# Attention, expert MLP and tanh MLP in one kernel: operand sums and low halves moved from GpSimd to VectorE in bundled operations, with narrow attend tiles

## The edit

The weight sums and low halves of the quads move from POOL to DVE, in the middle of DVE's work for the quad before; POOL has no work in the quads any more. The seven high copies (ACT) and the seven low differences become three operations each, of 256, 1,024 and 512 elements a partition; the sums stay four operations. On ACT the copies of products 1 and 2 and the first three hidden parts now stand ahead of most of the high copies. Attend reads a 64-row tile of the packed values for each head instead of a zero-padded 128-row tile, so that the padded buffers, their clearing and their copies go. In the tanh MLP's first three tiles the eviction of the transposed blocks moves from after slice 2 to after slice 1, on ACT and DVE. For quad 0 the same operations are placed among the last steps of the first group (DVE: sums at step GROUP_STEPS - 5, low halves at GROUP_STEPS - 2).

```diff
@@ buffers
-        OPERAND_OF = {0: A11, 5: A12, 6: A22}
+        OPERANDS = [(slice(0, 1), quad_up_raw[:, 0:2, 0:P].unsqueeze(1)),
+                    (slice(1, 5), op_sum[:, 1:5]),
+                    (slice(5, 7), quad_up_raw[:, 2:4, :].rearrange("p d (n f) -> p n d f", n=2))]
-        pp_flat = sb("pp_flat", "acc", 2 * qk, [P, 2, P])
+        pp = [sb(f"pp{i}", "hidden", o + (2 + i) * ppb, [P, 2, P]) for i in range(2)]
-        ppz = [sb("ppz0", "x", x_bytes + 2 * row_bytes + b3, [P, PAIRS, P]),
-               sb("ppz1", "hidden", o + 2 * ppb, [P, PAIRS, P])]
@@ POOL: the sums and low halves of the operands
-            def operand_sum(q, n, in0, in1, op, first=False):
-                if not first:
-                    pool.wait_ge(product_done, PRODUCTS * q + (n + 1 - PRODUCTS))
-                nc.gpsimd.tensor_tensor(out=op_sum[:, n], in0=in0, in1=in1, op=op).then_inc(op_summed, 1)
-            def operand_low(q, n):
-                from_ = OPERAND_OF[n] if n in OPERAND_OF else op_sum[:, n]
-                pool.wait_ge(op_high, PRODUCTS * q + n + 1)
-                nc.gpsimd.tensor_tensor(out=op_lo[:, n], in0=from_, in1=op_hi[:, n].bitcast(F32),
-                                        op=ALU.subtract).then_inc(op_low, 1)
...
-            with pool.Fori(1, ALL_QUADS) as q:
-                operands(q)
@@ PE: attend
-                pe.wait_ge(ppz_ready, 2 * (b + 1))
...
-                                          ppz[b % 2][:, pair, :], a2T[n % 2][:, g, :], start=True, stop=True)
+                                          pp[b % 2][64 * hh:64 * hh + 64, g, :],
+                                          a2T[n % 2][64 * hh:64 * hh + 64, g, :], start=True, stop=True)
@@ ACT: the copies into ppz are gone
-            def spread_pp(b):
...
@@ ACT: high halves of the operands
-                if n in OPERAND_OF:
+                which, from_ = OPERANDS[n]
+                if n == 1:
+                    act.wait_ge(op_summed, COMBOS * (q + 1))
+                else:
                     act.wait_ge(quad_up_loaded, 16 * (q + 1))
...
+                    act.wait_ge(product_done, PRODUCTS * (q - 1) + which.stop)
+                nc.scalar.activation(op_hi[:, which], from_, ACT.Copy).then_inc(op_high, 1)
@@ ACT: quad
                 quad_down_round(q, 1)
+                copy_product(q, 1, 3)
                 next_high(0)
-                copy_product(q, 1, 3)
+                copy_product(q, 2, 1)
+                part_high(q, 0, 1, C)
+                part_high(q, 1, 3, DD)
+                part_high(q, 2, 0, A)
                 next_high(1)
-                copy_product(q, 2, 1)
-                next_high(2)
-                part_high(q, 0, 1, C)
-                next_high(3)
-                part_high(q, 1, 3, DD)
-                next_high(4)
-                part_high(q, 2, 0, A)
-                next_high(5)
                 if chunk > 0 and TURN_QUAD <= h < TURN_QUAD + CHUNK_BLOCKS:
                     block_high((chunk - 1) * CHUNK_BLOCKS + h - TURN_QUAD)
                 part_high(q, 3, 2, B)
-                next_high(6)
+                next_high(2)
@@ ACT and DVE: ffn_tile
-                    if turning and f == 2 and tile < FFN_TURNS:
+                    if turning and f == 1 and tile < FFN_TURNS:
@@ DVE: form_pp
-                else:
-                    dve.wait_ge(ppz_ready, 2 * b)
...
-                        out=pp_flat[:, g, :], in0=bank[:, PP_BANK[min(b, 1)][g], 0:P],
+                        out=pp[b % 2][:, g, :], in0=bank[:, PP_BANK[min(b, 1)][g], 0:P],
@@ DVE: the new functions
+            def operand_sum(q, n):
+                if q > 0:
+                    dve.wait_ge(product_done, PRODUCTS * (q - 1) + n + 1)
+                if n == 1:
+                    dve.wait_ge(quad_up_loaded, 16 * (q + 1))
+                    ins = nc.vector.tensor_tensor(op_sum[:, 1], A21, A22, ALU.add)
+                if n == 2:
+                    dve.wait_ge(op_summed, COMBOS * q + 1)
+                    ins = nc.vector.tensor_tensor(op_sum[:, 2], op_sum[:, 1], A11, ALU.subtract)
+                if n == 3:
+                    dve.wait_ge(op_summed, COMBOS * q + 2)
+                    ins = nc.vector.tensor_tensor(op_sum[:, 3], A12, op_sum[:, 2], ALU.subtract)
+                if n == 4:
+                    ins = nc.vector.tensor_tensor(op_sum[:, 4], A11, A21, ALU.subtract)
+                ins.then_inc(op_summed, 1)
+            def operand_low(q, n):
+                which, from_ = OPERANDS[n]
+                dve.wait_ge(op_high, 3 * q + n + 1)
+                nc.vector.tensor_tensor(op_lo[:, which], from_, op_hi[:, which].bitcast(F32),
+                                        ALU.subtract).then_inc(op_low, which.stop - which.start)
@@ DVE: quad
+                next_sum(1)
                 add_copy(q, 3, 0, C, 1, C)
+                next_sum(2)
+                next_sum(3)
                 add_copy(q, 4, 1, B, 3, DD)
                 part_low(q, 0, 1, C)
+                next_sum(4)
                 add_copy(q, 5, 2, A, 0, A)
                 part_low(q, 1, 3, DD)
                 part_low(q, 2, 0, A)
...
                 part_low(q, 3, 2, B)
+                if q + 1 < ALL_QUADS:
+                    for n in range(3):
+                        operand_low(q + 1, n)
                 if chunk + 1 < TOKEN_CHUNKS:
                     for n in T_QUADS.get(h, ()):
                         t_combine(chunk + 1, n)
```

More of the change, by code:

```diff
@@ L181, in build_program @@
               sb("vS1", "acc", ALL_BLOCKS * D * 4 - vb, [P, KEY_CHUNKS + 1, D])]
-        pp_flat = sb("pp_flat", "acc", 2 * qk, [P, 2, P])
-        assert 2 * qk + 2 * P * 4 <= ALL_BLOCKS * D * 4 - vb
         o = 2 * qk
@@ L251, in build_program @@
         pads_ready = sem("pads_ready")
-        ppz_zeroed = sem("ppz_zeroed")
         p_ready = sem("p_ready")
@@ L265, in build_program @@
         ppt_ready = sem("ppt_ready")
-        ppz_ready = sem("ppz_ready")
         s2_done = sem("s2_done")
@@ L462, in _ @@
                                     pattern=[[-1, P]], channel_multiplier=1).then_inc(ident_ready, 1)
-            nc.gpsimd.memset(ppz[0][:], 0.0)
-            nc.gpsimd.memset(ppz[1][:], 0.0).then_inc(ppz_zeroed, 1)
             staged = stage + early_rows
@@ L577, in turn_packed @@
                     mm = nc.tensor.transpose(bank[:, PPT_BANK[min(b, 1)], 256 + g * P:256 + (g + 1) * P],
-                                             pp_flat[:, g, :], ident[:])
+                                             pp[b % 2][:, g, :], ident[:])
                 mm.then_inc(pp_turned, 1)
@@ L956, in attention_stage @@
                     copy_a1T(b)
-                if i == 4:
-                    spread_pp(b)
                 if i == 5:
@@ L995, in _ @@
             copy_a1T(0)
-            spread_pp(0)
             exp2(0, 0)
@@ L1020, in operand_high @@
             def operand_high(q, n):
-                if n in OPERAND_OF:
+                which, from_ = OPERANDS[n]
+                if n == 1:
+                    act.wait_ge(op_summed, COMBOS * (q + 1))
+                else:
                     act.wait_ge(quad_up_loaded, 16 * (q + 1))
-                    from_ = OPERAND_OF[n]
-                else:
-                    act.wait_ge(op_summed, COMBOS * q + n)
-                    from_ = op_sum[:, n]
                 if q > 0:
-                    act.wait_ge(product_done, PRODUCTS * (q - 1) + n + 1)
-                nc.scalar.activation(op_hi[:, n], from_, ACT.Copy).then_inc(op_high, 1)
+                    act.wait_ge(product_done, PRODUCTS * (q - 1) + which.stop)
+                nc.scalar.activation(op_hi[:, which], from_, ACT.Copy).then_inc(op_high, 1)
             for step in range(GROUP_STEPS):
@@ L1043, in _ @@
                 if step == GROUP_STEPS - 3:
-                    for n in range(PRODUCTS):
+                    for n in range(3):
                         operand_high(0, n)
@@ L1368, in t_combine, with dve_group0_step @@
                 ins.then_inc(t_step, 1)
-            for step in range(GROUP_STEPS):
+            def dve_group0_step(step):
                 if step % SLICES == 1 and step > SLICES:
@@ L1394, in _ @@
                         t_combine(0, n)
+                if step == GROUP_STEPS - 5:
+                    for n in range(1, 5):
+                        operand_sum(0, n)
+                if step == GROUP_STEPS - 2:
+                    for n in range(3):
+                        operand_low(0, n)
+            def operand_sum(q, n):
[18 more added lines that the diff above has]
+                                        ALU.subtract).then_inc(op_low, which.stop - which.start)
+            for step in range(GROUP_STEPS):
+                dve_group0_step(step)
             first_sums(TILES - 1)
@@ L1438, in quad, with next_sum @@
                 quad_down_rest(q, 1)
+                def next_sum(n):
+                    if q + 1 < ALL_QUADS:
+                        operand_sum(q + 1, n)
+                next_sum(1)
```

(3 more changed lines are left out.)

## The computation

```python
def sm_attn(qq, kk, vv):
    s = scale * np.matmul(qq, kk.transpose(0, 1, 3, 2))
    s = s - np.max(s, axis=-1, keepdims=True)
    a = np.exp(s)
    a = a / (np.sum(a, axis=-1, keepdims=True) + 1e-09)
    return np.matmul(a, vv)
# batch 4, heads 8, seq 576, head_dim 64, 32 packed queries p; everything f32
p_packed = sm_attn(p, k, v)
x = sm_attn(q, p_packed, p_packed)               # -> 2304 tokens x 512
# 4 experts of width 1024, weighted by normalised domain_probs
pr = domain_probs / (domain_probs.sum(-1, keepdims=True) + 1e-09)
for e in range(4):
    out += pr[:, e:e + 1] * (np.maximum(x @ w1[e], 0.0) @ w2[e])
# then an MLP of width 2048
h = out @ w_in
return (h - np.tanh(h)) @ w_out
```

## The kernel as it stood

| | before |
|---|---|
| time, median of 3 runs | 1276.83 us |
| profiled execution: time, span | 1277.25 us, 1275.0 us |
| PE busy | 1249.8 us (98%) |
| DVE busy | 850.0 us (67%) |
| ACT busy | 539.7 us (42%) |
| POOL busy | 393.5 us (31%) |
| DVE busy in 400 to 600 us (quads) | 136.04 of 200 us |
| PE's wait at L758 for DVE x_lo L1400 | 8.2 us in 3 waits, longest 2.8 |
| attend matmuls (L622), busy | 18.0 us, 96 records |

### Profiler output for the unedited kernel

How to read it: one execution, slowest core, us unless ns; L and a number is a source line. 1 busy time by engine, 2 the same in 40 slices (tenths; PEclk the granted TensorE clock), 3 DMA queues, 4 the chain that set the end, 5 groups by cost and what they waited for, 6 DMA issues and landing times.

```text
span 1275.0 us, 18958 instructions
## 1 busy us (share of the span) xinstructions
PE 1249.8 (98%) x6343; PEld 1082.6 (85%) x6343; DVE 850.0 (67%) x1409; ACT 539.7 (42%) x1167; POOL 393.5 (31%) x479
## 2 busy tenths in 40 slices
PE   8999999999999999999999999999899999999998
PEld 6988998888888888888888888887678888888887
DVE  6645586777555677755556666556667777777767
ACT  3323244444444444444444444434444354454434
POOL 2100045666555555655555555520000000000000
PEclk9999999999999999999999999999999999999999
DMA  7321012222222222112222222210000100000011
GB/s 299 111 75 71 1 34 66 66 66 66 66 66 66 67 67 66 67 66 66 74 78 71 75 83 67 66 49 17 17 17 17 33 16 17 25 8 1 33 66 49
DMA packets 20485, 74.37 MB, mean 58 GB/s; under 512 B 2256, under 2 KB 2256, under 8 KB 19024
## 3 DMA queue, kind: packets, MB, share of 16 engines
q1 hardware_dynamic: 20432, 73.71, 16.9%
HBM read 68.98 MB, written 4.72 MB: 58 GB/s over the span
## 4 chain that ended last, share of the span: by engine, by line
PE 42%; POOL 24%; issue 16%; DMA 11%; DVE 4%; POOLq 2%; ACT 1%; SPq 0%; DVEq 0%
POOL op_lo L486 13%; POOL op_sum L480 11%; DMA quad_up_raw<-quad_up 11%; PE bank L758 5%; PE bank L759 5%; PE bank L760 5%; PE bank L750 4%; PE bank L748 4%; PE bank L749 4%; PE bank L622 1%; PE bank L687 1%; PE bank L703 1%; PE bank L689 1%; PE bank L688 1%; PE bank L591 1%
## 5 line engine op out<-in xcount | busy, mean ns | idle before, releaser
L1456 DVE SCALAR_TENSOR_TENSOR acc<-bank,pn,acc 128x512 f32<-128x512 f32 x252 | 181.1, 747 | 92.9 <-PE bank L822 92.7
L480 POOL TENSOR_TENSOR op_sum<-quad_up_raw 128x256 f32<-128x256 f32 x84 | 83.7, 996 | 391.3 <-PE bank L789 271.5
L820 PE MATMUL bank<-quad_down_hi,part_hi 128*128 128x512 f32 x504 | 197.2, 391 | 0.0
L822 PE MATMUL bank<-quad_down_hi,part_lo 128*128 128x512 f32 x504 | 196.8, 391 | 0.0
L821 PE MATMUL bank<-quad_down_lo,part_hi 128*128 128x512 f32 x504 | 196.6, 390 | 0.0
L1060 ACT ACTIVATE quad_down_hi<-quad_down_raw 128x512 fp32r<-128x512 f32 x84 | 52.9, 629 | 262.3 <-PE bank L822 262.3
L1414 DVE TENSOR_TENSOR bank<-bank,part_copy 128x384 f32<-128x384 f32 x126 | 71.4, 567 | 96.3 <-ACT part_copy L1066 62.7
L486 POOL TENSOR_TENSOR op_lo<-op_sum,op_hi 128x256 fp32r<-128x256 f32 x168 | 127.8, 794 | 0.0
L758 PE MATMUL bank<-down_hi,h_hi 128*128 128x512 f32 x288 | 116.0, 403 | 9.8 <-DVE x_lo L1400 8.2
L786 PE MATMUL bank<-t_hi,op_hi 128*128 128x384 f32 x336 | 116.8, 348 | 5.7 <-ACT part_copy L1066 2.5
L748 PE MATMUL bank<-x_hi,up_hi 128*128 (+2 forms) x320 | 118.0, 369 | 0.0
(11 more groups left out here) (143 smaller groups left out, 2583.1 us busy)
## 6 DMA issues: line engine op xcount, KB each, us to landing
quad_up_raw<-quad_up SPq DMA_DIRECT2D x42, 512.0 KB, 3.3
quad_down_raw<-quad_down SPq DMA_DIRECT2D x42, 512.0 KB, 3.3
stage<-weights SPq DMA_DIRECT2D x14, 512.0 KB, 3.2
qT<-q_t SPq DMA_DIRECT2D x4, 1152.0 KB, 7.8
vS<-v_s SPq DMA_DIRECT2D x4, 1024.0 KB, 6.3
out<-acc SPq DMA_DIRECT2D x4, 1024.0 KB, 4.3
kT<-k_t SPq DMA_DIRECT2D x3, 1152.0 KB, 5.0
kT<-k_t SPq DMA_DIRECT2D x2, 576.0 KB, 4.7
```

What stands on the lines that cost most here:

```text
L480: nc.gpsimd.tensor_tensor(out=op_sum[:, n], in0=in0, in1=in1, op=op).then_inc(op_summed, 1)
L820: nc.tensor.matmul(to, s_hi, w_hi, start=(f == 0), stop=False)
L822: mm = nc.tensor.matmul(to, s_lo, w_hi, start=False, stop=(f == 1))
L1456: nc.vector.scalar_tensor_tensor(out=acc[:, i, :], in0=bank[:, n % 4, :], scalar=prob[:, i, expert:expert + 1], in1=acc[:, i, :], op0=ALU. ...
```

## On the chip

Run time stayed within half a per cent, up by 0.34%.

The changed kernel takes 1281.41 us (median of 8 runs, 1280.97 to 1282.29) against 1277.20 us before (8 runs): ratio 1.0034, 95% interval 1.0023 to 1.0045. It is 4.2 us slower.

What follows compares the result with a forecast made beforehand. In the 42 quads TensorE was taken to run almost without gaps, with VectorE and ScalarE keeping ahead. Terms: -18 + 10 - 6 - 4 + 28 + 8 = +18 us, 15 taken as likeliest: 1292 us, range 1262 to 1312.

Steps and rivals of the forecast that it cites:

- A quad with combinations will stall 2 us, 28 us in all.: In 14 quads, TensorE's fifth down block waits for the first accumulation, about 2 us each: 28 us lost.
- The other 28 quads will stall 0.3 us each, 8 us.: In quads without combinations, with 2 us more room, the fifth down block stalls 0.3 us each: 8 us lost.
- The wait for the third product's eviction goes, 18 us, and 10 come back because dependent sums hold up the second add.: In the quads, copies first remove 18.1 us of weight-load waits; two sums before VectorE's second add give back 10 us.
- The narrow attend tiles give 4 us.: In attend, the narrow tiles may take away 4 of their 18 us.
- The earlier eviction of the transposed blocks gives 6 of 8.2 us.: Transposes of the last chunk move one slice up, removing most of an 8.2 us wait, say 6 us.
- the combinations gain a little without GpSimd: In the 14 quads with token combinations, these gain a little without GpSimd; no separate size given.

## Review

### Why the forecast missed

The forecast was 1292 us, a loss of 15 us; measured was 1281.41, a loss of 4.2 us (0.34%). The direction was right, the size was not. By stage, the 42 quads grew from 675.0 to 697.6 us, while the stage ahead of them became 4.5 us and the tanh MLP behind them 13.9 us shorter.

**The main cause of the measured loss** is the order of VectorE's work at the end of a quad. The low halves of the next quad's weight blocks (256, 1,024 and 512 elements, 0.42 + 1.22 + 0.68 us) and, in 14 quads, two token combinations (0.95 us each) stand ahead of the first accumulation into acc, and TensorE's fifth down block cannot start before it. With the combinations alone moved behind the second accumulation, and all else as changed, the kernel took 1257.91 us: 23.5 us less than the changed kernel and 18.5 less than the kernel before. Its quads took 673.8 us, 1.2 less than before the change, so this order accounts for all of the 22.6 us by which the quads grew.

**Term by term:**

- *A quad with combinations will stall 2 us, 28 us in all.* Right in mechanism, a little large: the weight loads waited for the first accumulation 12.5 us in the first chunk's seven such quads and 14.2 in the second's, 26.7 us or 1.9 each; moving the combinations back gained 23.5 us.
- *The other 28 quads will stall 0.3 us each, 8 us.* Near in sum, but they split: nine waits in the last chunk, whose quads also form weight rows of the next layer, came to 6.5 us, and the plain quads, which do neither, did not wait at all. But their room is thin, 0.3 us in a plain quad of the first chunk from the end of the first accumulation to the start of the fifth block: with two of the four sums moved later on VectorE, which delays its chain, they waited too, and the kernel took 1316.05 us.
- *The wait for the third product's eviction goes, 18 us, and 10 come back because dependent sums hold up the second add.* Right: the old wait is gone and the weight loads wait 12.4 us before the last product. The plain quad went from 15.95 to 15.76 us, which over 42 quads would be 8 us, as forecast.
- *The narrow attend tiles give 4 us.* The first quad starts 4.5 us earlier; attend's matmuls went from 18.0 to 11.1 us busy. That part was not tried by itself, and the stage holds other changes too, such as the copies that went.
- *The earlier eviction of the transposed blocks gives 6 of 8.2 us.* **This is the step that failed**, in size: the tanh MLP became 13.9 us shorter by the traces, and the move gave 12.8 us when put into the kernel before by itself (1263.62 against 1276.4 us). The forecast took the 8.2 us for which the profile has TensorE idle ahead of the down projection as the whole price of the wait, and kept a part back. The wait goes entirely, 2.9 to 3.0 us in each of three tiles by the starts of the matmuls; and behind each wait seven steps between matmuls were taken at a granted clock of 0.50, 1.6 us more, a cost that the forecast put at nothing. Filling the wait with 18 small transposes on TensorE, without shortening it, took away 3.7 us by itself (1272.74 us).

So the parts that lie in the quads came to 22.6 us where 28 were forecast (-18 + 10 + 28 + 8), and the parts outside to -18.4 where -10 were. The forecast sum, 18 us, was the difference of 46 us of losses and 28 us of gains; two misses of 5 and 8 us, both to the same side, leave 4.2 of it.

The forecast also had the combinations gain a little without GpSimd, and VectorE's combinations did become faster once GpSimd was idle: the first row is from the kernel before, the second from the changed one, both over the quads.

```profile
L1367 DVE TENSOR_TENSOR t_lo<-t_sum,t_hi 128x768 fp32r<-128x768 f32 x8 | 10.5, 1352 | 0.0
```

```profile
L1312 DVE TENSOR_TENSOR t_lo<-t_sum,t_hi 128x768 fp32r<-128x768 f32 x8 | 7.3, 951 | 0.0
```

Each such operation took 0.4 us less on the mean; that GpSimd's work was the cause was not tried by itself. The Trainium skill ("SBUF — State Buffer", section "Who interferes with whom") says that a VectorE instruction with two SBUF inputs contends with a GpSimd instruction that reads SBUF, over a port pair that only one of the two holds at a time. The rows fit it: the combinations, on two SBUF operands, gained (1352 to 951 ns), and the accumulation, which reads PSUM, hardly did (747 to 744 ns). But the low halves of the down weights (quad_down_lo), on two SBUF operands as well, took 692 ns before and after, though 41 of their 84 ran beside GpSimd's work in the kernel before; there it was GpSimd's sum, begun 0.04 us after them, that took longer, 1.25 us where a sum of the same shape later in the quad took 0.74.

### What to carry to other kernels

When work moves onto an in-order engine, look first at which later result another engine waits for, and place the new work behind it: here the same operations cost 23.5 us more ahead of two accumulations than behind them. Where TensorE stood still, read the spacing of the next ten matmuls too: what they lose at a lower granted clock comes on top of the wait that the profile names. Two waits on one chain are not two gains: taking time from the earlier one alone can hand it to the later one.

### What the runs showed of the hardware

A standstill of 2.70 to 2.84 us of TensorE was followed by a granted clock of 0.50 for some 3 us, three times in the kernel before. The changed kernel's standstills of up to 1.73 us in the quads left the clock at 1.00. The variant of the changed kernel with two of the sums later on VectorE stood still for 2.11 to 2.51 us in each of its 14 quads with combinations: behind ten of these standstills the clock was 0.50 and matmuls started 0.43 us apart, and behind four, of 2.11 to 2.23 us, it stayed at 1.00, so here the length alone did not decide it. The mean was 0.94 to 0.96 in its stretches of such quads. The Trainium skill ("TensorE: Matmul & The Clock Gate", "Part 1: The HAM clock gate") has the idle array fall from 2.4 to 1.2 GHz; the rows agree on the two levels.

Attend's matmuls over 64 rows, alternating between the upper and the lower half of the array, took 0.92 us for eight records where the padded ones over 128 rows took 1.46, first before, then after:

```profile
52.05 1.46 PE L622 MATMUL bank<-a2T,ppz 128*128 128x192 f32 x8
```

```profile
50.09 0.92 PE L585 MATMUL bank<-a2T,pp 64*128 64x192 f32 x8
```

By busy time that is 1.6 times. By their starts it is more: the eight lie within 0.60 us instead of 1.14, in pairs 7 ns apart, one matmul of each half of the array. The Trainium skill ("TensorEngine Tiling (Array Packing)", "Theoretical Speedup") gives up to two times for a contraction of 64 or less; the starts show 1.9 times.
